# Attention and two MLP layers: a new order of steps in attention, a new opening and a new hand-over

## The edit

- The places are now Q, 0, 1, 2, 3, K, L, 4 to 8; three turns come a step later.
- P V comes in six groups of two, two and one key tiles, twice, and stands ahead of the fill in a step. o is copied at steps 16 and 23 (18 and 25 before).
- q and k of pair 1 are loaded from ScalarE's queue; SyncE's queue has a new order for the first pairs. ScalarE does one small Exp before its first step.
- TensorE does idle transposes, 14 before the first step and 5 at each of the first steps.
- ScalarE makes the high part of q and k ahead of the copy of a turn. The first weights are split three steps earlier, and x's first tile is split one step after o's first copy of the last pair.

```diff
-        LAYOUT = ["Q", 0, 1, "K", 2, 3, "L", 4, 5, 6, 7, 8]
+        LAYOUT = ["Q", 0, 1, 2, 3, "K", "L", 4, 5, 6, 7, 8]
         TURNS = [(5, 0, False), (7, 1, False), (8, 2, False), (9, 3, False), (10, 0, True),
-                 (11, 4, False), (12, 5, False), (13, 6, False), (15, 7, False), (16, 4, True)]
+                 (12, 4, False), (13, 5, False), (14, 6, False), (15, 7, False), (16, 4, True)]
-        PV = {14: [(0, 0), (0, 1), (0, 2), (0, 3)], 15: [(0, 4)], 19: [(1, 0), (1, 1), (1, 2)],
-              21: [(1, 3)], 23: [(1, 4)]}
+        PV = {13: [(0, 0), (0, 1)], 15: [(0, 2), (0, 3)], 16: [(0, 4)],
+              20: [(1, 0), (1, 1)], 22: [(1, 2), (1, 3)], 23: [(1, 4)]}
-        FIRST_OUT, SECOND_OUT = 18, 25
+        FIRST_OUT, SECOND_OUT = 16, 23
         def drain_step(n0, l):
-            return l - BODY - UNDER_WAY if static(n0) and n0 == PAIRS - 2 else None      # UNDER_WAY = 3
+            return l - BODY if static(n0) and n0 == PAIRS - 2 else None
         # SyncE's queue
             load_qk(0, 0)
             sp.dma_start(tau_c[:], tau.partition_broadcast(P)).then_inc(tau_in, DMA)
-            load_qk(1, 1)
+            sp.wait_ge(filled, 1)
+            load_raw_q(sp, 2, 0)
+            stack(0, 0)
+            stack(1, 1)
             load_v(0, 0)
-            stack(0, 0)
-            load_qk(2, 0)
-            stack(1, 1)
+            sp.wait_ge(filled, k_filled(0))
+            load_raw_k(sp, 2, 0)
             load_v(1, 1)
         # ScalarE, one step
+                if later.prepares:
+                    qk_high(later)
                 for turn in turns_at(n0, l):
                     copy_turned(turn)
                 if later.turns_last:
                     copy_last(later)
-                if later.prepares:
-                    qk_high(later)
...
-                if m == IN1_AHEAD:
+                if m == FIRST_OUT - POS + 1:
                     split_x(0, 0)
         # ScalarE, before the first step
+            load_raw_q(act, 1, 1)
+            load_raw_k(act, 1, 1)
+            act.wait_ge(ident_ok, 2)
+            nc.scalar.activation(one_exp[:], ident[:, 0:1], ACT.Exp)
         # TensorE
+            def run_idle(turns):
+                for _ in range(turns):
+                    nc.tensor.transpose(o_bank[:, 0:P], ident[:], ident[:])
             pe.wait_ge(ident_ok, 2)
+            run_idle(14)
             pe.wait_ge(padded, PADDED)
             def emit(n0, l):
-                fill(Use(n0, l + 2), n0, l + 2)
-                for t in turns_at(n0, l):
-                    turn(t)
                 for back in (l % POS, l % POS + POS):
                     t = Use(n0, l - back)
                     if t.inside:
                         for group, c in PV.get(back, ()):
                             times_v(t.pair, t.parity, group, c)
+                fill(Use(n0, l + 2), n0, l + 2)
+                if static(n0) and n0 == 0 and l < QUIET:      # QUIET = 4; l begins at -5
+                    run_idle(5)
+                for t in turns_at(n0, l):
+                    turn(t)
```

## The computation

```
# q, k, v: (4, 8, 576, 64); x: 2304 tokens of 512; d_ff = 2048
scores = (q @ k.T) / sqrt(64)
scores = where(scores >= max(scores) - tau, scores, -1e9)
attn = exp(scores - max(scores)); attn = attn / (sum(attn) + 1e-9)
x = attn @ v                                  # heads side by side: (2304, 512)
h = x @ w_in;  x = (s * relu(h)**2 + b) @ w_out                     # first layer
h = x @ w_in2; out = (max(h, 0) + alpha * min(h, 0)) @ w_out2       # second layer
```

## Baseline

| | before |
|---|---|
| median of three runs | 1133.92 us (1133.73 to 1134.54) |
| the profiled execution's own time | 1132.36 us |
| span of its profile | 1130.3 us |
| TensorE, VectorE, ScalarE, GpSimd busy over the span | 97%, 47%, 45%, 23% |
| the same in the window 100 to 200 us, all of it attention | 98.19, 87.11, 76.58, 60.69 us |
| TensorE busy in 0 to 20 us and in 20 to 40 us | 10.82 and 16.49 us |
| TensorE busy in 310 to 320 us, the end of attention | 5.53 us |
| start of the first layer's first matmul | 320.33 us |

### One profiled run, no edit

The page is one execution under the profiler, slowest core; times in us unless marked ns, Lnnn a source line. Parts: engine busy times, 40 slices in busy tenths (PEclk is TensorE's granted clock), DMA queues, the critical chain, the costliest instruction groups (busy, mean ns, idle before and its releaser), DMA issues.

```text
span 1130.3 us, 18957 instructions
## 1 busy us (share of the span) xinstructions
PE 1097.9 (97%) x5785; PEld 889.0 (79%) x5785; DVE 527.2 (47%) x1008; ACT 510.5 (45%) x941; POOL 262.3 (23%) x440
## 2 busy tenths in 40 slices
PE   6899999999889999999999999899999999999998
PEld 5677777777668888888888889788888888888887
DVE  6788888888633332232233236622332332232232
ACT  4677777777654332232232226633333333333343
POOL 2556556565554400000000008700000000000000
PEclk9999999999999999999999999999999999999999
DMA  6665655655111100000000005400000000000010
GB/s 151 164 158 138 151 143 139 152 134 130 51 38 47 47 19 0 0 0 0 0 0 0 0 0 140 121 1 1 29 9 0 0 37 0 0 37 0 0 38 19
DMA packets 86549, 59.21 MB, mean 52 GB/s; under 512 B 49376, under 2 KB 69872, under 8 KB 86512
## 3 DMA queue, kind: packets, MB, share of 16 engines
q1 hardware_dynamic: 86512, 58.76, 20.3%
HBM read 30.94 MB, written 4.72 MB: 32 GB/s over the span
## 4 chain that ended last, share of the span: by engine, by line
PE 90%; SPq 2%; ACT 2%; POOL 2%; issue 1%; DVE 1%; DMA 1%; ACTq 0%; DVEq 0%
PE psum L836 23%; PE psum L837 23%; PE psum L838 23%; PE psum L954 6%; PE psum L923 6%; PE psum L865 3%; PE psum L867 3%; PE psum L949 1%; PE psum L846 1%; SPq L374 1%; POOL wout_lo L485 1%; POOL win_lo L482 1%; ACT pt L580 1%; PE psum L931 1%; PE psum L920 1%
## 5 line engine op out<-in xcount | busy, mean ns | idle before, releaser
L836 PE MATMUL psum<-x_hi,win_hi 128*128 128x512 f32 (+1 forms) x640 | 238.9, 373 | 1.4 <-DVE x_lo L767 1.4
L837 PE MATMUL psum<-x_lo,win_hi 128*128 128x512 f32 (+1 forms) x640 | 238.4, 373 | 0.0
L838 PE MATMUL psum<-x_hi,win_lo 128*128 128x512 f32 (+1 forms) x640 | 238.4, 372 | 0.0
L836 PEld LDWEIGHTS psum<-x_hi,win_hi 128*128 128x128 f32 x640 | 120.5, 188 | 25.2 <-DVE x_lo L767 2.5
L837 PEld LDWEIGHTS psum<-x_lo,win_hi 128*128 128x128 f32 x640 | 120.6, 188 | 22.9
L838 PEld LDWEIGHTS psum<-x_hi,win_lo 128*128 128x128 f32 x640 | 120.3, 188 | 23.2
L785 DVE SCALAR_TENSOR_TENSOR act_r<-act_n,nalpha,act_r 128x512 f32<-128x512 f32 (+1 forms) x80 | 55.9, 698 | 159.3 <-ACT act_r L638 159.2
L717 DVE SCALAR_TENSOR_TENSOR ex<-psum,thr,ex 128x576 f32<-128x576 f32 x144 | 117.2, 814 | 22.3 <-ACT ex L558 20.0
L774 DVE SCALAR_TENSOR_TENSOR act_r<-act_r,s_c 128x512 f32<-128x512 f32 (+1 forms) x80 | 68.6, 858 | 121.8 <-ACT act_r L627 121.8
L505 POOL TENSOR_SCALAR ex<-ex,none_in,rinv 128x576 f32<-128x576 f32 x144 | 118.5, 823 | 20.1 <-DVE rinv L728 13.6
L777 DVE SCALAR_TENSOR_TENSOR g_lo<-act_r,b_c,g_hi 128x512 fp32r<-128x512 f32 (+1 forms) x80 | 60.2, 752 | 134.3 <-ACT g_hi L630 134.3
(11 more groups left out here) (89 smaller groups left out, 1631.8 us busy)
## 6 DMA issues: line engine op xcount, KB each, us to landing
k_twice<-k_hi SPq DMA_DIRECT2D x64, 144.0 KB, 2.5
stage<-in_moe_w_out_dram SPq DMA_DIRECT2D x32, 256.0 KB, 2.6
out_dram<-stage SPq DMA_DIRECT2D x18, 256.0 KB, 2.2
raw_q<-in_q_dram SPq DMA_DIRECT2D x32, 128.0 KB, 2.4
raw_k<-in_k_dram SPq DMA_DIRECT2D x32, 128.0 KB, 2.6
raw_v<-in_v_dram SPq DMA_DIRECT2D x16, 256.0 KB, 2.6
q_both<-q_hi SPq DMA_DIRECT2D x32, 128.0 KB, 2.3
q_both<-q_lo SPq DMA_DIRECT2D x32, 128.0 KB, 2.3
```

Of the source, the lines that this page charges most:

```text
L836: nc.tensor.matmul(dst, lhs[0], rhs[0], start=first, stop=False)
L837: nc.tensor.matmul(dst, lhs[0], rhs[1], start=False, stop=False)
L838: return nc.tensor.matmul(dst, lhs[1], rhs[0], start=False, stop=final)
```

## A guess before measuring

It took VectorE's busy time, 15.75 us of an 18.08 us pair, as the nearer floor in steady attention. Steady part 4, opening 5 and end 4 made 13 us off 1133.9: 1121 us, range 1110 to 1129.

## On the chip

The edit saved 1.2% of the run time.

| | before | after |
|---|---|---|
| median | 1133.91 us (1133.73 to 1134.54, four runs) | 1120.72 us (1120.51 to 1121.23, four runs) |
| the profiled execution's own time | 1132.36 us | 1120.80 us |
| span of its profile | 1130.3 us | 1119.0 us |

The ratio is 0.9882, with a 95% interval of 0.9867 to 0.9897: 13.2 us faster, where 1121 us was forecast. The two spans differ by 11.3 us.

The account below looks back on a forecast made before the run.

Parts of the forecast that it names:

- The end: End of attention: x's split behind o's copy takes off about 2 us of standstill and 2 us of slow matmuls, 4 us.
- The opening: First pairs: 4 of 5.8 us waiting for stacked K go, early Exp removes the 1.28 us table load; about 5 us.
- The idle transposes: Opening: they may lift TensorE's clock earlier; nothing counted beyond the opening's about 5 us.
- The steady part: Steady attention: P V groups of eight halve the 1.88 us block; some 0.3 us less per pair, about 4 us over 14.
- the nearer floor: Steady attention: VectorE's busy time, 15.75 us of an 18.08 us pair, as TensorE's recorded share hides gaps.
- The other half of the step: Steady attention: sixteen P V matmuls block scores 1.88 us, VectorE runs out of filled banks; groups of eight halve that.
- The layers: MLP layers, most of the span: not touched, so only the attention stage and its two ends can move.
- The risk named: Steady attention: o's copies at 16 and 23, K beside L, cost 1 us more a pair: 1140 us; chance slower 0.08.

## Afterwards

### Why the total was right and two of its terms were not

The measured 13.2 us come, in the profiles, to 6.9 us from the end of attention, 2.2 us from MLP code that was not touched, 1.6 us from the opening and 0.6 us from the steady part, 11.3 us in all; the rest lies outside them, since the profiled execution of before took 1.55 us less than its median. The main cause is the end of attention: from the row maximum of tile 0 of pair 14 to the first layer's first matmul 51.95 us became 45.03 us. ScalarE's copy of o moved from behind the split of x's first tile to ahead of it, and pairs 14 and 15 run through faster in their new order.

**The end, forecast at 4 us, was right in mechanism and too small.** The forecast put the split behind o's copy and counted 2 us of TensorE's standstill and 2 us of its slow matmuls. ScalarE had split x's first tile before it copied o out, TensorE stood still for 4.5 us, and then took 3.94 us for sixteen matmuls, in a stretch whose granted clock the windows give as 0.66 over 316 to 320 us, and as 0.50 over 316 to 318, which is the lower of TensorE's two levels, 1.2 of 2.4 GHz (us, busy times as above, clock, DMA share, GB/s):

```profile
311.00:315.50 4.50, 0.09 (x1) 0.00 (x0) 1.89 (x3) 4.23 (x10) 2.54 (x2) 0.98 0.00 0
...
316.00:318.00 2.00, 2.00 (x10) 1.08 (x8) 0.64 (x2) 0.00 (x0) 0.00 (x0) 0.50 0.00 0
```

After the change TensorE stood still for 1.51 us, and that group took 2.37 us at a granted clock of 1.00. With the split moved by one step in the kernel before and nothing else, the standstill was 2.39 us, the group took 2.37 us at a granted clock of 1.00, and the first layer started 3.57 us earlier; that is the forecast term, confirmed. With the new places, P V groups and copy steps alone in the kernel before, the stretch from tile 0 of pair 14 was 44.38 us, 7.6 us less. So about 4 us more, for which the forecast had no term, come from the order of the last pair: o's copy has only the last tile's copies beside it, 1.5 us of standstill are left instead of 4.5, and pair 15 finishes its tiles sooner (from tile 0 of pair 14 to that of pair 15 there are 17.24 us, before 17.95; from there to its last maximum 13.55 us, before 15.22). That the finer groups bring this was not tried apart from the new places.

**The opening, forecast at 5 us, brought 1.6 us** in the two profiles, with an uncertainty of about 1 us. The step that failed was that 4 of TensorE's 5.8 us of waiting for the stacked copies of K would become time. Those waits went, down to 0.8 us, but they were a sign and not the limit: SyncE's queue issues DMAs nearly without a pause, 0.4 to 0.6 us each, from 0.75 us until pair 2 is stacked, and that length hardly changed. Pair 2's stacking began at 40.20 us before and 39.15 us after. The six issues that left the queue had taken 3.6 us there (5.20 to 8.84 us). Of that, 1.5 us went into the queue's new wait for the first transposes (5.15 to 6.61 us) and 1.2 us into pair 1's issues of `q_pad` (3.12 us instead of 1.88). Tile 0 of pair 1 came 3.1 us earlier and that of pair 2 only 1.6. With pair 1's six loads back in SyncE's queue the kernel took 1124.05 us, 3.3 us more; with five loads that nobody needs there, and the idle work that stood ahead of pair 1's q, taken out of the way, it took 1117.28 us, 3.4 us less, of which the profile shows 2.5 us ahead of the layers. Another part was paid for: with loads from both queues the first transposes started at 5.57 to 6.15 us in seven profiles, and with SyncE's queue alone at 4.45 to 4.72 us in seven others, so the table load of 1.28 us, which now runs beside them, is hidden, but the high part of q starts at 6.92 us instead of 7.31, only 0.4 us earlier. The idle transposes, for which nothing was counted, brought nothing: without them the time was 1120.71 us. The Trainium skill's page "DMA: Bandwidth & Descriptors", section "Issuing engines are not separate DMA queues", says that the issuing engines share the same DMA engines, so that spreading only saves issue time; the two observations, earlier stacking and a later first landing, fit it.

**The steady part, forecast at 4 us, brought 0.6 us.** That is 0.05 us a pair in place of 0.3. The step that failed was the reading that TensorE's share "hides gaps" and that VectorE's 15.75 us a pair is the nearer floor. TensorE's work set the period, the time from one pair to the next: with 0.53 us of matmuls added to tile 2 of each pair it rose by 0.53 us after the change and by 0.55 us before it. The other half of the step, that shorter groups spare VectorE its waits for scores, came out the other way: these waits rose from 3.5 to 11.4 us in the window 100 to 200 us, and cost nothing. TensorE's recorded idle time in this window went from 1.8 us to none, some 0.3 us a pair, but its own work grew by nearly as much, in part by the cut itself: sixteen matmuls of P V took 1.88 us in one piece and take 2.02 us in two. Nor is VectorE's busy time the next floor: with 2.1 us of matmuls left out per pair the period fell only to 17.45 us after and 17.29 us before. What sets that second limit was not found. TensorE still waits there, after the change mostly for banks that VectorE frees (1.7 us in 100) and before it for the bank of turns that ScalarE empties (3.5 us in 100), so it need not be the same limit in both. In the new places the finer groups are needed: with the groups joined again to sixteen matmuls at a time the period was 19.76 us and the time 1145.07 us. What they do in the old places was not tried.

**The layers, of which the forecast said that they could not move, brought 2.2 us.** A full tile of 512 tokens in the first layer took 88.49, 88.41 and 88.34 us instead of 88.77, 88.69 and 88.62. Eight full tiles, four in each layer, make 8 x 0.28 = 2.2 us. With only the four-byte tile of the early Exp allocated in the kernel before, and nothing using it, the tiles took the new times to the hundredth and the kernel 2.4 us less. So the place of the buffers behind it in SBUF decides, not the new opening. The trace says which matmuls change: in the second tile those that read `wout` started 0.2290 us apart before and 0.2274 us apart after, those that read `win` 0.2330 and 0.2331 us apart, each over 189 to 192 starts. With 192 of each in a tile, a number worked out from 88.5 us at 0.23 us each, that is 0.28 us. Why the address matters to them stays open.

**The risk named, 1 us more per pair by o's copies ahead of the exponentials, did not show in the time.** The period went from 18.09 to 18.04 us. VectorE did wait more for scores, as the risk said, but on a path that did not set the period.

The total was within 0.3 us of the forecast, and that closeness is luck: a term too small at the end (2.9 us) and one that was missing (2.2 us), with the 1.9 us that the profiles do not cover, made up for two that were too large (3.4 us each). The direction was not luck: the end alone, whose mechanism was read rightly, is over half of the gain.

### What to carry to other kernels

A wait that goes away is only worth what the next event gains: follow one event, such as each pair's first maximum, through both traces before crediting it, and look for a queue that issues without pause. To learn whether an engine sets the pace, add a known piece of work to it and see how much comes back, at more than one place if it can be had; its busy share does not tell, and neither does the busy share of the engine behind it. Behind a long standstill of TensorE look at the granted clock: here the standstill cost its own 4.5 us and 1.6 us more in the matmuls that followed. When untouched code changes speed, allocate the change's new tiles alone in the old kernel before crediting its logic.

### What the runs showed of the hardware

- Four unused bytes a partition, allocated ahead of the layers' buffers, changed the time of a full tile by 0.3% (88.77 to 88.49 us) and of the kernel by 2.4 us. In the first layer's second tile matmuls that read `wout` started 0.2290 us apart before, and 0.2274 us apart after and with the unused bytes alone; those that read `win` 0.2330 and 0.2331 us apart.
- After 4.5 us with nearly no work TensorE's granted clock read 0.50, the lower of its two levels, from 316 to 318 us, and sixteen matmuls took 3.94 us. After standstills of 1.51 and 2.39 us it read 1.00, and the same sixteen took 2.37 us.
- Matmuls of 288 columns started 0.24 us apart until about 25 us in the kernel before, and 0.13 us apart from their first at 12.69 us after the idle transposes. The Trainium skill, "TensorE: Matmul & The Clock Gate", section "Wait — 56ns, not 53.3ns?", gives columns over 1.2 GHz for the lower level and columns over 2.4 GHz plus about 2.5 ns for the upper one; by it 288 columns would take 0.240 and 0.1225 us, an estimate. The first agrees, the second is a little short of the trace (0.13 us). The granted clock of the windows did not show the slower spacing where it was: it reads 1.00 for 10 to 20 us before, with the matmuls 0.24 us apart.
- The opening scatters from one profile to another: tile 0 of pair 2 came at 51.35 us in the kernel before and at 53.10 us in the one with the four unused bytes. Whether the bytes have a part in that was not tried apart.
- The change from one layer's weights to the next, in the first layer's fifth tile, took between 48.3 and 50.7 us in the profiles of these kernels, whose code is the same there (from the first copy behind the fourth tile to the first behind the fifth). A single profile is uncertain by some 2 us for that reason; the medians are what to compare.
